# Turning the experts' x and y in 32x32 blocks on VectorE instead of whole on TensorE

### Which function is being tuned?

```python
# 1. attention with top-k mask: q, k, v of (2, 8, 576, 64) -> x of (1152, 512)
# 2. mixture of experts: N=1152 tokens, D=512, E=8 experts, F=1024, capacity 288
logits = x @ w_gate
expert_idx = np.argmax(logits, axis=1)
...
for i in range(N):
    e = expert_idx[i]
    if counts[e] < capacity:
        disp[e, counts[e]] = x[i]
...
h = np.maximum(np.einsum('ecd,edf->ecf', disp, w1), 0.0)
y = np.einsum('ecf,efd->ecd', h, w2)
...
        out[i] = gate_w[i] * y[expert_idx[i], pos[i]]
# 3. dense layers: F2=2048
h = x @ w_in
g = (a[0] + a[1]*h + a[2]*h*h + a[3]*h*h*h) / (1 + |b[0]|*|h| + |b[1]|*h*h + 1e-6)
out = g @ w_out
```

### What does the change do?

DVE has a transpose of 32x32 blocks. It now turns x and y: `rows` holds the slot rows in blocks, block row s of column block a on partition 32a+s, and four DVE transposes per expert give xT, another four take y out of the four PSUM banks into `y_blocks`. A block transpose leaves the partition's block where it is, so rows in memory have their 512 columns in another order, and what writes or reads them follows: x is normalised into that order in two operations instead of one, and the rows of w_gate and w_in are loaded in it, in four DMAs each. Slot rows are loaded and stored in four DMAs of 128 columns (512 B runs) per expert instead of one and three with whole rows (2 KB runs). PE's transposes of x and y, both copies of y out of PSUM before them and the row copies after them go. ACT and DVE now split x from SBUF instead of PSUM.

```diff
-        rows = at("slot_rows", o_a + 18432, [SP_, ST, DM])
+        rows = at("slot_rows", o_a + 18432, [P, CAP // BL, P])
...
-        yT = at("yT", o_x + 4608, [P, DC, CAP])
-        yrow = [at(f"y_rows{i}", o_x + 9216 + i * 2048, [SP_, DM]) for i in range(ST)]
+        y_blk = at("y_blocks", o_x + 4608, [P, CAP // BL, P])
+        xT = at("xT", o_x + 9216, [P, DC, CAP])
...
+        def in_blocks(t, a):
+
+            return t.rearrange("(b s) k -> s b k", s=BL)[:, :, a * P:(a + 1) * P]
+
+        def blocks_of(t, a):
+
+            return t[a * BL:(a + 1) * BL]
...
             def load_rows(e):
-                sp.dma_start(rows[:], slot_rows(xs, e * CAP, CAP).rearrange("(s p) d -> p s d", p=SP_)
-                             ).then_inc(s_rin, 16)
+                for a in range(BB):
+                    sp.dma_start(blocks_of(rows, a), in_blocks(slot_rows(xs, e * CAP, CAP), a)).then_inc(s_rin, 16)
 
             def store_rows(e):
-                for s in range(ST):
-                    sp.wait_ge(s_yr, e * ST + s + 1)
-                    sp.dma_start(slot_rows(ys, e * CAP + s * SP_, SP_), yrow[s][:]).then_inc(s_yo[s], 16)
+                sp.wait_ge(s_yt, (e + 1) * DC)
+                for a in range(BB):
+                    sp.dma_start(in_blocks(slot_rows(ys, e * CAP, CAP), a), blocks_of(y_blk, a)).then_inc(s_yo, 16)
...
# DVE
+            def x_turned(e, d):
+
+                dve.wait_ge(s_rin, (e + 1) * 16 * BB)
+                if not (isinstance(e, int) and e == 0):
+                    dve.wait_ge(s_xl, (e - 1) * DC + d + 1)
+                nc.vector.transpose(xT[:, d, :], rows[:, :, d * BL:(d + 1) * BL]).then_inc(s_xt, 1)
...
             def y_out(e):
 
                 dve.wait_ge(s_w2d, e * 8 + 8)
-                for d in (1, 3):
-                    nc.vector.tensor_copy(yT[:, d, :], bank(2 + d)[:, 0:CAP]).then_inc(s_yd, 1)
+                if not (isinstance(e, int) and e == 0):
+                    dve.wait_ge(s_yo, e * 16 * BB)
+                for d in range(DC):
+                    nc.vector.transpose(y_blk[:, :, d * BL:(d + 1) * BL],
+                                        bank(2 + d)[:, 0:CAP].rearrange("p (b s) -> p b s", s=BL)).then_inc(s_yt, 1)
...
                     low_piece(e * 8 + f, 2 * (1 - odd) + f // NQ, f // NQ, f % NQ)
+                    if X0 - 1 <= f < X0 - 1 + DC and not last:
+                        x_turned(e + 1, f - X0 + 1)
                     if X0 <= f < X0 + DC and not last:
-                        x_low(e + 1, 1 - odd, f - X0, t_use(i, 7 * odd + f + 1))
+                        x_low(e + 1, 1 - odd, f - X0)
...
# ACT
-                    if f == 0 and not first:
-                        y_out(e - 1)
-                    if 1 <= f <= ST and not first:
-                        y_rows_out(e - 1, f - 1, t_use(i, 7 * odd + f), not (isinstance(e, int) and e == 1))
+                    if f == NQ and not first:
+                        act.wait_ge(s_w2d, e * 8)
...
# PE
             def w2_step(e, odd, f):
                 pe.wait_ge(s_hl, e * FC + f + 1)
-                if f == 0 and not (isinstance(e, int) and e == 0):
-                    pe.wait_ge(s_ya, e * 2)
-                    pe.wait_ge(s_yd, e * 2)
                 for d in range(DC):
+                    if f == 0 and not (isinstance(e, int) and e == 0):
+                        pe.wait_ge(s_yt, (e - 1) * DC + d + 1)
...
-                    if 1 <= f <= ST and not first:
-                        y_turn(f - 1, t_use(i, 7 * odd + f))
-                    if X0 <= f < X0 + DC and not last:
-                        x_turn(e + 1, f - X0, t_use(i, 7 * odd + f + 1))
```

More of the change, by code:

```diff
@@ L34 @@
 XG = H // 2
-SP_ = 96
-ST = CAP // SP_
+BL = 32
+BB = P // BL
 DC = DM // P
@@ L238, in fused @@
         s_xl = sem("xT_low")
[L239 to L242, removed]
+        s_xt = sem("xT_turned")
+        s_yt = sem("y_turned")
+        s_yo = sem("y_out")
         s_g2 = [sem(f"x2_rows_in{i}") for i in range(TG)]
@@ L257, in fused, with x_heads, over_d @@
         s_od = [sem(f"out_stored{i}") for i in range(TG)]
+        def x_heads(n, t, c0, cn):
+            by = xa[:, n * DM:(n + 1) * DM].rearrange("p (t u c r) -> p t c u r", t=2, u=2, c=DC)
+            return by[:, t, c0:c0 + cn]
+        def over_d(t, cn):
+            return t.unsqueeze(2).unsqueeze(3).to_broadcast([P, cn, 2, BL])
         GATED = (range(0, LAST), range(LAST, NT))
@@ L276, in w2_unit @@
             return w2[e].rearrange("(c p) d -> p c d", p=P)
-        def win_unit(u):
-            return w_in[:, u * F:(u + 1) * F].rearrange("(c p) f -> p c f", p=P)
         def wout_unit(u):
@@ L383, in fused, with t_use @@
                     TK[x, st] = len(TK) + 1
-        def t_use(i, c):
-            return c % 2, i * 7 + c // 2
+        def t_use(c):
+            return c % 2, c // 2
         G_AT = (1, 2, 3)
         T_AT = (8, 9, 10, 11)
-        def x_bank(e, d, use):
-            return bank((6, 7, 2, 3)[d] if isinstance(e, int) and e == 0 else 6 + use[0])
         def x2_bank(g, d):
-            if g == 0:
-                return bank((6, 7, 3, 4)[d] if t_use(0, T_X2)[0] == 0 else (7, 6, 4, 3)[d])
-            return bank(6 + t_use(0, T_X2 + 4 * g + d)[0])
+            return bank((6, 7, 3, 4)[d]) if g == 0 else bank(6 + t_use(4 * g + d)[0])
         X0 = 3
-        T_X0 = 0
-        T_LAST = 7 * (E - 1) + 4
-        T_X2 = T_LAST + 3
         block = ctx.enter_context(nc.Block())
@@ L437, in _ @@
             load_k(2, H, 2 * H)
-            sp.dma_start(wg[:], w_gate.rearrange("(c p) e -> p c e", p=P)).then_inc(s_wg, 16)
+            for c in range(DC):
+                sp.dma_start(wg[c * BL:(c + 1) * BL], w_gate.rearrange("(c a r) e -> c r a e", a=BB, r=BL)[c]
+                             ).then_inc(s_wg, 16)
             sp.dma_start(ab[:, 0:4], a.partition_broadcast(P)).then_inc(s_ab, 16)
@@ L453, in load_unit @@
             def load_unit(e, which):
+                if isinstance(e, int) and e >= E and which == 0:
+                    u = e - E
+                    for c in range(DC):
+                        sp.dma_start(raw[0][c * BL:(c + 1) * BL].rearrange("r (a f) -> r a f", a=BB),
+                                     w_in[:, u * F:(u + 1) * F].rearrange("(c a r) f -> c r a f", a=BB, r=BL)[c]
+                                     ).then_inc(s_raw[0], 16)
+                    return
                 if not isinstance(e, int):
@@ L459, in load_unit @@
                 else:
-                    src = (win_unit, wout_unit)[which](e - E)
+                    src = wout_unit(e - E)
                 sp.dma_start(raw[which][:].rearrange("p (c f) -> p c f", c=(DC, FC)[which]), src
@@ L490, in expert @@
                 if not last:
-                    sp.wait_ge(s_xl, e * 4 + 4)
+                    sp.wait_ge(s_xt, (e + 1) * DC)
                     load_rows(e + 1)
@@ L578, in normalise @@
                 pool.wait_ge(s_ri, 2 * n + 2)
-                nc.gpsimd.tensor_tensor(xa[:, n * DM:(n + 1) * DM].rearrange("p (h d) -> p h d", h=H), xu[:, :, 0:D],
-                                        rv[:].unsqueeze(2).to_broadcast([P, H, D]), ALU.mult).then_inc(s_xn, 1)
+                for t in range(2):
+                    by_c = xu[:].rearrange("p (c t) d -> p t c d", t=2)[:, t, :, 0:D]
+                    ins = nc.gpsimd.tensor_tensor(
+                        x_heads(n, t, 0, DC), by_c.rearrange("p c (u r) -> p c u r", u=2),
+                        over_d(rv[:].rearrange("p (c t) -> p t c", t=2)[:, t], DC), ALU.mult)
+                ins.then_inc(s_xn, 1)
             def first_low(which, c):
@@ L640, in _ @@
                         bounds_check=SLOTS - 1, oob_is_err=False).then_inc(s_sd, 16)
-            for s in range(ST):
-                pool.wait_ge(s_yo[s], 16 * E)
+            pool.wait_ge(s_yo, 16 * BB * E)
             def gather(t):
@@ L844, in last_x @@
                 dve.wait_ge(s_ri, 2 * LAST + 2 * half + 2)
-                c0 = LAST * DM + half * XG * D
-                nc.vector.tensor_tensor(xa[:, c0:c0 + XG * D].rearrange("p (h d) -> p h d", h=XG), x_ps[:, :, 0:D],
-                                        r_.unsqueeze(2).to_broadcast([P, XG, D]), ALU.mult).then_inc(s_xn, 1)
+                for t in range(2):
+                    by_c = x_ps.rearrange("p (c t) d -> p t c d", t=2)[:, t, :, 0:D]
+                    ins = nc.vector.tensor_tensor(
+                        x_heads(LAST, t, half * XG // 2, XG // 2), by_c.rearrange("p c (u r) -> p c u r", u=2),
+                        over_d(r_.rearrange("p (c t) -> p t c", t=2)[:, t], XG // 2), ALU.mult)
+                ins.then_inc(s_xn, 1)
             for half in range(2):
@@ L864, in low_piece, with x_low @@
                                         ALU.subtract).then_inc(s_wl, 1)
-            def x_low(e, par, d, use):
-                bk, turn = use
+            def x_turned(e, d):
[3 more added lines that the diff above has]
```

(51 more changed lines are left out.)

### What did one profiled run look like?

The page is one execution under the profiler, slowest core; times in us unless marked ns, Lnnn a source line. Parts: engine busy times, 40 slices in busy tenths (PEclk is TensorE's granted clock), DMA queues, the critical chain, the costliest instruction groups (busy, mean ns, idle before and its releaser), DMA issues.

```text
span 822.1 us, 15909 instructions
## 1 busy us (share of the span) xinstructions
PE 758.3 (92%) x5562; PEld 710.3 (86%) x5562; DVE 641.7 (78%) x1614; ACT 512.2 (62%) x930; POOL 357.9 (44%) x523
## 2 busy tenths in 40 slices
PE   5899999999999998839999999999859999999997
PEld 4788888998888888739999999999758998999896
DVE  3999999999999999725555545555469988888885
ACT  6676766666677775525545555554557767677773
POOL 4656555454668774140000000000039768766674
PEclk9899999999999999959999999999969999999999
DMA  9730000500000220033474666555711002000101
GB/s 195 174 134 14 2 14 1 218 14 2 15 2 14 104 69 36 2 144 132 133 249 146 201 192 218 175 172 194 262 39 38 1 1 78 1 0 1 39 1 38
DMA packets 47499, 71.22 MB, mean 87 GB/s; under 512 B 21313, under 2 KB 22849, under 8 KB 47426
## 3 DMA queue, kind: packets, MB, share of 16 engines
q1 hardware_dynamic: 45986, 65.56, 25.6%
q0 software_dynamic: 1440, 4.72, 1.7%
HBM read 56.12 MB, written 14.16 MB: 85 GB/s over the span
## 4 chain that ended last, share of the span: by engine, by line
PE 64%; DVE 23%; issue 5%; POOL 3%; ACT 2%; DMA 2%; DVEq 0%; ACTq 0%; POOLq 0%
PE bank L1404 17%; PE bank L1405 16%; PE bank L1406 16%; DVE best L719 8%; DVE pairs L721 5%; PE bank L1291 4%; DVE best L740 3%; DVE pairs L738 2%; DVE pairs L702 2%; PE bank L1267 2%; PE bank L1257 2%; PE bank L1398 1%; PE bank L1390 1%; DVE joined L749 1%; PE bank L1243 1%
## 5 line engine op out<-in xcount | busy, mean ns | idle before, releaser
L923 DVE RECIPROCAL r<-c 128x384 f32<-128x384 f32 x48 | 122.5, 2552 | 25.5 <-POOL c L658 25.3
L863 DVE TENSOR_TENSOR wl<-raw,wh 128x1024 fp32r<-128x1024 f32 x72 | 87.5, 1224 | 67.5 <-ACT wh L1088 67.5
L994 ACT ACTIVATE probsT<-bank 96x768 f32<-96x768 f32 x72 | 58.1, 807 | 97.1 <-PE bank L1274 97.1
L719 DVE MAX8 best<-pairs 128x8 f32<-128x288 f32 x288 | 117.0, 452 | 0.0
L647 POOL DMA_INDIRECT x_rows<-slots_out,slot_index x9 | 11.3, 1254 | 238.7 <-DMA slots_out<-y_rows 237.2
L1291 PE MATMUL bank<-v_rows,probsT 96*128 96x65 f32 (+1 forms) x960 | 106.3, 264 | 3.9 <-ACT probsT L994 3.6
L1291 PEld LDWEIGHTS bank<-v_rows,probsT 96*128 96x128 f32 (+1 forms) x960 | 102.0, 181 | 8.5 <-ACT probsT L994 7.0
L721 DVE MATCH_REPLACE8 pairs<-best,pairs 128x288 f32<-128x288 f32 x216 | 95.8, 452 | 0.0
L560 POOL TENSOR_TENSOR pairs<-scores 128x288 int32<-128x288 int32 x72 | 57.5, 799 | 68.9 <-ACT scores L980 68.1
L1404 PE MATMUL bank<-xTh,wh 128*128 128x288 f32 x256 | 79.4, 310 | 0.0
L1088 ACT ACTIVATE wh<-raw 128x1024 fp32r<-128x1024 f32 x72 | 75.3, 1055 | 2.6
(11 more groups left out here) (143 smaller groups left out, 2156.7 us busy)
## 6 DMA issues: line engine op xcount, KB each, us to landing
raw<-in_moe_w SPq DMA_DIRECT2D x16, 2048.0 KB, 9.1
slots_in<-zeros SPq DMA_DIRECT2D x18, 256.0 KB
slot_rows<-slots_in SPq DMA_DIRECT2D x8, 576.0 KB, 10.1
slots_out<-y_rows SPq DMA_DIRECT2D x24, 192.0 KB, 8.8
raw<-in_moe_w_in SPq DMA_DIRECT2D x2, 2048.0 KB, 8.9
v_rows<-in_v SPq DMA_DIRECT2D x16, 144.0 KB, 4.4
out_rows<-out_rows SPq DMA_DIRECT2D x9, 256.0 KB, 2.3
q_rows<-in_q SPq DMA_DIRECT2D x8, 256.0 KB, 3.0
```

Source lines behind the costliest of these rows:

```text
L719: ins = nc.vector.max(best, cur)
L863: nc.vector.tensor_tensor(piece(wl[slot], c), piece(raw[which], c), piece(wh[slot], c).bitcast(F32), ALU.subtract).then_inc(s_wl, 1)
L923: nc.vector.reciprocal(rS[x][:], cS[x][:]).then_inc(s_d2, 1)
L994: nc.scalar.activation(pT[x % 2][:], T_ps[0:KP, 0:KJ * P], ACT.Exp, scale=SCALE).then_inc(s_ex, 1)
```

### How fast was the old version?

| | |
|---|---|
| median of 3 runs | 824.85 us (824.2 to 826.0) |
| the profiled execution, time / span | 823.83 / 822.1 us |
| PE busy | 758.3 us, 92% |
| DVE busy | 641.7 us, 78% |
| ACT busy | 512.2 us, 62% |
| POOL busy | 357.9 us, 44% |
| chain that ended last, PE / DVE | 64% / 23% |
| DMA packets, of them under 512 B / under 2 KB | 47499, 21313 / 22849 |
| PE busy, 400 to 580 us, in the experts | all of it |
| DMA share there | 0.45 to 0.80 |

### What was expected?

The prediction took PE, without a gap, to bound the expert stage. It summed 824.85 - 17 (transposes off PE) + 1 (end) + 1 (start) + 3 (stalls) = 813 us, range 804 to 822.

### Faster or slower?

New time over old: 0.9845, so faster.

The kernel after takes 812.02 us (median of 4 runs, 810.91 to 812.44) against 824.81 us before (824.2 to 826.0): the ratio is 0.9845, with a 95% interval of 0.983 to 0.986. The change is faster by 12.8 us, 1.6%.

The account below looks back on a forecast made before the run.

Parts of the forecast that it names:

- PE's gain: Expert stage: transposes of y (9.2 us) and x (about 8 us) leave PE's stream, together 17 us, all on the path.
- The price of the turnings: Expert stage on PE: 0.44 us per four transposes of y, 21 groups; 0.11 us or less per x transpose, 28 groups.
- DVE's transposes: Expert stage: eight per expert on DVE, 0.35 to 0.5 us each, with next to no wait of PE for them.
- The 3 us allowed for stalls: Slot rows land 10.1 us after issue; DVE waits for them in order, one step earlier than PE did: 3 us lost.
- The strongest way to the other side: Experts: rows land at about 16 us, DVE delays h's low half, PE stalls 3 us seven times: 829 us; slower overall 0.09.
- The ends: First load of slot rows and last store of y: 1 us lost at each.
- The start: First load of slot rows, landed in 4.2 us before: smaller pieces may add 1 us.
- The end: Last y: transposes about 1.8 us, then the whole store in 512 B pieces, perhaps 5 us; 1 us lost.

### Why was the prediction right?

**The main cause.** PE was the limit of the expert stage, without a gap, and the change took 168 transposes out of its stream of matmuls there (and 24 more from its two ends). From the first to the last expert matmul the kernel took 222.0 us before and 206.9 us after. With x alone moved to DVE this stretch fell by 6.1 us, with y alone by 9.1 us, and the two add up to the 15.1 us of both. All other stretches together lost a little.

**PE's gain was predicted at 17 us and came at 15.1.** The price of the turnings was right. For y the distances between starts gave 21 groups of 0.44 us, 9.2 us, and with y alone moved 9.1 were measured. For x the prediction had put 8 us, and 28 groups of 0.28 us come to that; but with x alone moved only 6.1 were measured. What was missing in the sum is mainly the clock: before, twelve transposes of x ran on PE ahead of the first expert. Now PE stands idle until DVE has turned x, and its first 4 us of matmuls run at the granted clock of 0.50. The first 24 matmuls took 5.1 us after and 3.9 before, so this is 1.2 us of the missing 1.9; another 0.2 us is one late start of PE inside the experts, and the rest was not traced. With 30 idle transposes ahead of the experts the stretch fell from 206.9 to 204.8 us. Part of this slow start was there before too, so these 2.1 us do not come from the change in full. And the 1.2 us are partly chance: in a kernel with PE's program of before, and only x's columns in the new order, the first 24 matmuls took 5.2 us as well.

**DVE's transposes cost PE next to nothing, as predicted.** In a row they take 0.39 us each, one alone 0.47 us, within the estimate of 0.35 to 0.5. The banks of y come free in time: with each turned twice PE waited 4.0 us, with once not at all. By the Trainium skill ("VectorE: DVE Perf Modes", section "Rules for kernel authors") a 32x32 transpose within a bank is fastest on DVE. No run here compares the engines on one such block. For a tile of 128x288 the traces go the other way: a turning of x cost PE's stream 0.28 us and costs DVE 0.39 to 0.47. What paid here is that DVE had room and PE had none.

**The 3 us allowed for stalls were too many, they were 0.2.** DVE did wait for slot rows inside the experts, 12.4 us in six of them, since it now asks for them in its own order. PE came late once, by 0.2 us, behind the longest of these waits. With the waits removed by an earlier load the experts took 206.7 us instead of 206.9.

**The strongest way to the other side was sound in its mechanism, but its cause did not come.** The prediction had said that four times as many pieces might put the landing of the rows at 16 us instead of 10.1, that DVE would then hold back the low half of h and stop PE about 3 us in each of seven experts, and that the time would be 829 us. The pieces did little of that: from the first issue of an expert's rows to the last landing it took 10.3 to 12.0 us inside the experts, against 9.6 to 10.8 before. But with the rows issued about 9 us later PE waited 14.0 us in seven places, the experts took 20.2 us more, 2.9 us for each, and the kernel took 829.5 us. A part of that, about 5 us, is not the waiting but the lower clock after three of the stops. The change as it stands lies at this edge: in one expert 0.7 us of slack was left, in another none, and PE started 0.2 us late.

**The ends cost 1.8 us, predicted 2, in another division.** The start lost 0.3 us and not 1: cutting the row DMAs of the kernel before into 512 B runs left that stretch as it was (8.7 us against 8.8). The end lost 1.5 us and not 1. Two things make it up. The whole last store now waits for all turning: its four DMAs start 1.4 us apart from first to last, and the last lands 3.8 us after its issue, 5.2 us in all, where the last of three landed in 2.3 us before; the shorter chain of DVE transposes instead of copies and PE transposes gives 1.8 us of it back (1.6 us against 3.4 from the copies to the last row copy's end). These 5.2 us are transfer and not issuing: with two of the four DMAs issued by ACT the last went out 0.85 us earlier and landed no earlier, and the DMA engines, which load weights beside the store, stood at a share of 1.0 or more from 576 to 584 us. Also, the one buffer of y was still being stored when DVE wanted it; with that store issued ahead of a weights' load the stretch fell from 18.7 to 17.4 us. By the Trainium skill ("DMA: Bandwidth & Descriptors", section "Specifications") 512 B is the size from which a transfer can run at full rate. The traces agree roughly: with the rows of the kernel before cut into such pieces the DMA engines' share in the experts rose from 0.56 to 0.58 at the same 183 GB/s. The rows are 7.1 of 36.6 MB there, so an estimate from these numbers is that small pieces took 15 to 20% more of the engines for the same bytes. In that kernel the 2.5 us lost at the end were the issuing of twelve DMAs, not their transfer.

**How the sum came out right.** It had 17 of gain and 5 of losses. Measured were 15.1 and 1.8 in the profiles, and the medians differ by 12.8 us. So a gain 2 us too high and losses 3 us too high made up for each other; the predicted 813 against the measured 812.0 is partly luck. The attention before the experts ended 1.9 us later in the profiled execution after than in the one before. That was no part of the change: the end of the attention moved between 358.0 and 361.0 us over the runs, with x in either order, and with only x's new order put in the kernel took 824.7 us against 824.4.

### What carries over to other kernels?

On an engine without gaps the price of an instruction is the distance between the starts around it, with and without it; that number times the count forecast the gain of y within 0.1 us, and that of x but for what the clock took at the start. Moving such work to an engine that runs in order moves its waits too, so ask who is behind it in that order: 12.4 us of waits on DVE cost 0.2, 34.1 us cost 20. Work that seems useless at the head of a stage may be what has brought PE to its full clock, and a store cut into many DMAs costs at the one place where nothing hides it: twelve by their issuing, four by their transfer beside a load of weights.

### What did the runs show of the hardware?

- PE's granted clock stood at 0.50 for the first 4 us of matmuls after an idle stretch of about 13 us. The time varies: with the same PE program the first 24 matmuls took 3.9 us in the kernel before and 5.2 us in the one with x's columns in the new order. Thirty transposes of an identity in the wait for the rows brought it to 1.00 before the first useful matmul, at no cost that shows, and took 2.1 us off the stretch. A hundred more behind the experts kept it at 1.00 into the dense stage.
- Seven stops of PE inside the experts, of 1.65 to 2.9 us, fell into two kinds. After three of them (1.7, 2.5 and 2.9 us) the granted clock went to 0.50 and about 1.6 us more were lost; after four (1.65 to 1.85 us) it stayed at 1.00. The length of the stop alone did not decide it.
- With the slot rows' last store of the kernel before cut into twelve DMAs, each took 0.43 us to issue and the whole 5.5 us, while the transfer behind the last took 1.6 us.
- Of four DMAs of 144 KB issued by one engine the last was issued 1.4 us after the first. Issuing two of them from a second engine did not make the rows land earlier: the transfer behind the last issue took 3.93 us instead of 3.05 at the first load, and 4.75 instead of 3.77 at the last store.
- Runs of 512 B instead of 2 KB for the slot rows, a fifth of the bytes, raised the DMA engines' share from 0.56 to 0.58 at the same 183 GB/s in the kernel before. In the kernel after the share was 0.66 at 195 GB/s, a tenth more per byte than 0.56 at 183; the pieces alone do not account for that, and what does was not traced. DMA was still not the limit inside the experts.
